# Order of the operand sums around block 7, and a raw buffer of its own for the last weight pair, in an attention and two-MLP kernel

### What does this kernel compute?

```python
# q, k, v: (4, 8, 768, 64); chunks of 32 queries, each on 8 memory keys and 56 neighbours
a = softmax(q_c @ k_full.T / 8)
x = (a @ v_full) laid out as (3072, 512)
def _moe_ref(x, w_in, w_out):            # w_in (512, 2048), w_out (2048, 512)
    h = x @ w_in
    g = h * np.cos(h)
    return g @ w_out
def _moe2_ref(x, w1, w2, w3, w_out):     # w1..w3 (512, 768), w_out (768, 512)
    h = np.maximum(np.maximum(x @ w1, x @ w2), x @ w3)
    return h @ w_out
```

### Which lines change?

The sums of weight pair 5 move from block 7 to block 6, and so do the sums of g unit 0, whose load is issued earlier. The raw data of weight pair 7 get a buffer of their own in space that attention has left, so that pairs 6 and 7 are both loaded around the start of block 7; their sums stand in block 7, at f = 7 and f = 14. The high and low parts of pair 5 and of g units 0 to 2 stand a few steps earlier in block 7, and those of pair 7 one unit earlier in the second stage. No work is added or left out.

```diff
--- before.py
+++ after.py
@@ -151,6 +151,11 @@
         prob = work[:, 8448:9984].rearrange("p (j a r k) -> p j a r k", j=NSUB, a=PAIRS, r=2)
         raw_w = raw_at(work[:, 9984:11776])
 
+        raw_w_last = raw_at(work[:, 7424:9216])
+
+        def raw_w1(p):
+            return raw_w_last if p == FPAIRS - 1 else raw_w
+
         graw = [raw_at(work[:, 3840 + RAWCOLS * i:3840 + RAWCOLS * (i + 1)]) for i in range(2)]
         y11, y12, y21, y22, p5_kept = [work[:, 7424 + 512 * i:7424 + 512 * (i + 1)] for i in range(5)]
 
@@ -232,7 +237,7 @@
         h_done, u_copied, turns_done = sem("h_done"), sem("u_copied"), sem("turns_done")
         r_done, sin_done, square_done, g_done = sem("r_done"), sem("sin_done"), sem("square_done"), sem("g_done")
         g_stored = sems("g_stored", 3)
-        w1_landed, w1_sums, w1_high, w1_ready = sem("w1_landed"), sem("w1_sums"), sem("w1_high"), sem("w1_ready")
+        w1_landed, w1_sums, w1_high, w1_ready = sems("w1_landed", 2), sem("w1_sums"), sem("w1_high"), sem("w1_ready")
         g_landed, g_sums, g_high, g_ready = sems("g_landed", 2), sem("g_sums"), sem("g_high"), sem("g_ready")
         unit_done = sem("unit_done")
         whole_done = {p: sem(f"whole{p}_done") for p in ORDER1[:-1]}
@@ -328,8 +333,9 @@
                 if n >= 2:
                     sp.wait_ge(g_ready, n - 1)
                 else:
-                    sp.wait_ge(pv_done, SUBS)
                     sp.wait_ge(qk_done, SUBS)
+                    if n:
+                        sp.wait_ge(pv_done, SUBS)
                 sp.dma_start(graw[n % 2][:, 0:4, :].rearrange("p (k j) c -> p k (j c)", k=2),
                              g_dram[2 * p:2 * p + 2, :, 2 * HALF * b:2 * HALF * (b + 1)].rearrange("k p c -> p k c"))\
                   .then_inc(g_landed[n % 2], 16)
@@ -414,9 +420,11 @@
             load_qk(3 * NSUB)
             for n in range(2 * NSUB + 1, SUBS):
                 load_v(n)
+                if n == SUBS - 3:
+                    load_g(0)
                 if n + 3 < SUBS:
                     load_qk(n + 3)
-            for n in range(4):
+            for n in range(1, 4):
                 load_g(n)
             for n in range(UNITS1):
                 if n % FPAIRS == 2 and n > 2:
@@ -487,13 +495,15 @@
                     .then_inc(g_stored[i % 3], 16)
 
             def load_w1(p):
-                if p:
+                if p == FPAIRS - 1:
+                    pool.wait_ge(o_ready, SUBS)
+                elif p:
                     pool.wait_ge(w1_ready, p)
                 else:
                     pool.wait_ge(wi_ready, NF)
                 for k in range(2):
-                    pool.dma_start(raw_w[:, k:4:2, :], w1_in[2 * p + k, :, 512:1024].rearrange("p (i c) -> p i c", i=2))\
-                        .then_inc(w1_landed, 16)
+                    pool.dma_start(raw_w1(p)[:, k:4:2, :], w1_in[2 * p + k, :, 512:1024].rearrange("p (i c) -> p i c", i=2))\
+                        .then_inc(w1_landed[p // (FPAIRS - 1)], 16)
 
             def load_w2(u):
                 if u == 0:
@@ -559,9 +569,10 @@
                     load_w1(t)
                 if t == 5 and p == 6:
                     load_w1(5)
-                if t == 7 and p == 3:
+                if t == 6 and p == 7:
+                    load_w1(7)
+                if t == 7 and p == 0:
                     load_w1(6)
-            load_w1(7)
             load_w2(0)
             sums_w2(0)
             load_w2(1)
@@ -908,7 +919,7 @@
                     act.wait_ge(h_done, FPAIRS * (p + 2))
                 elif p == 7:
                     act.wait_ge(h_done, TILES)
-                act.activation(operand(p)[:, 0, :, :], raw_w, ACT.Copy, scale=-2 * PI).then_inc(w1_high, 1)
+                act.activation(operand(p)[:, 0, :, :], raw_w1(p), ACT.Copy, scale=-2 * PI).then_inc(w1_high, 1)
 
             def high_g(n, part):
                 act.wait_ge(g_sums, 4 * n + 2 * part + 2)
@@ -1018,15 +1029,15 @@
                     if 1 <= t < 6 and f == 10:
                         high_w1(t - 1)
                     if last:
-                        if f == 2:
+                        if f == 0:
                             high_w1(5)
-                        elif f == 6:
+                        elif f == 4:
                             high_g(0, 0)
                             high_g(0, 1)
-                        elif f == 10:
+                        elif f == 8:
                             high_g(1, 0)
                             high_g(1, 1)
-                        elif f == 13:
+                        elif f == 12:
                             high_g(2, 0)
                             high_g(2, 1)
             cosine(TILES - 1)
@@ -1035,7 +1046,7 @@
                 b, i = divmod(n, FPAIRS)
                 if n == 0:
                     high_w1(6)
-                elif n == 3:
+                elif n == 2:
                     high_w1(7)
                 if i == FPAIRS - 1:
                     act.wait_ge(whole_done[1], b + 1)
@@ -1179,8 +1190,8 @@
                                          op1=ALU.mult).then_inc(g_done, 1)
 
             def sums_w1(p):
-                dve.wait_ge(w1_landed, 32 * p + 32)
-                r = raw_w
+                dve.wait_ge(w1_landed[p // (FPAIRS - 1)], 32 * p + 32 if p < FPAIRS - 1 else 32)
+                r = raw_w1(p)
                 dve.tensor_tensor(r[:, 5, :], r[:, 0, :], r[:, 2, :], ALU.subtract).then_inc(w1_sums, 1)
                 dve.wait_ge(w1_sums, 4 * p + 1)
                 dve.tensor_tensor(r[:, 2, :], r[:, 2, :], r[:, 3, :], ALU.add).then_inc(w1_sums, 1)
@@ -1192,7 +1203,7 @@
             def low_w1(p):
                 dve.wait_ge(w1_high, p + 1)
                 w = operand(p)
-                dve.scalar_tensor_tensor(out=w[:, 1, :, :], in0=raw_w, scalar=-2 * PI, in1=w[:, 0, :, :].bitcast(F32),
+                dve.scalar_tensor_tensor(out=w[:, 1, :, :], in0=raw_w1(p), scalar=-2 * PI, in1=w[:, 0, :, :].bitcast(F32),
                                          op0=ALU.mult, op1=ALU.subtract).then_inc(w1_ready, 1)
 
             def sums_cols(r, done, base):
@@ -1320,40 +1331,39 @@
                             if t < NBLK - 2:
                                 shift(n + NSUB + 2)
                             x_low(n + 2)
-                    if 1 <= t < 6 and f == 5:
+                    if 1 <= t < 7 and f == 5:
                         sums_w1(t - 1)
+                    if t == 6 and f == 9:
+                        sums_g(0)
                     if 1 <= t < 6 and f == 14:
                         low_w1(t - 1)
                     if last:
                         if f == 0:
-                            sums_w1(5)
+                            sums_g(1)
                         elif f == 2:
-                            sums_g(0)
+                            low_w1(5)
                         elif f == 4:
-                            low_w1(5)
-                            sums_g(1)
-                        elif f == 8:
                             low_g(0, 0)
                             low_g(0, 1)
+                        elif f == 7:
+                            sums_w1(6)
+                        elif f == 8:
+                            low_g(1, 0)
+                            low_g(1, 1)
                         elif f == 10:
                             sums_g(2)
                         elif f == 12:
-                            low_g(1, 0)
-                            low_g(1, 1)
-                        elif f == 14:
-                            sums_w1(6)
-                        elif f == 15:
                             low_g(2, 0)
                             low_g(2, 1)
+                        elif f == 14:
+                            sums_w1(7)
             gated(TILES - 1)
 
             for n in range(UNITS1):
                 b, i = divmod(n, FPAIRS)
                 if n == 0:
                     low_w1(6)
-                elif n == 2:
-                    sums_w1(7)
-                elif n == 4:
+                elif n == 3:
                     low_w1(7)
                 if n and n + 2 < UNITS1:
                     sums_g(n + 2)
```

### What did one profiled run look like?

The page is one execution under the profiler, slowest core; times in us unless marked ns, Lnnn a source line. Parts: engine busy times, 40 slices in busy tenths (PEclk is TensorE's granted clock), DMA queues, the critical chain, the costliest instruction groups (busy, mean ns, idle before and its releaser), DMA issues.

```text
span 1001.7 us, 18402 instructions
## 1 busy us (share of the span) xinstructions
PE 962.1 (96%) x7564; PEld 933.3 (93%) x7564; DVE 675.9 (67%) x926; ACT 516.0 (52%) x689; POOL 210.2 (21%) x231
## 2 busy tenths in 40 slices
PE   5989999999999999999999999999999999999998
PEld 4878889898989899989999999999999999999998
DVE  4355666566665568997998989866736546577761
ACT  1586786867778788333433334543323224444441
POOL 3341111112121212100100000662100000584610
PEclk6799999999999999999999999999999999999999
DMA  9983656574653434443445434432020031324532
GB/s 223 227 212 101 185 149 187 145 201 129 192 165 111 149 131 155 149 145 125 149 145 172 148 106 133 140 120 92 32 95 32 33 127 48 121 95 146 192 116 84
DMA packets 65395, 135.41 MB, mean 135 GB/s; under 512 B 5920, under 2 KB 27424, under 8 KB 65312
## 3 DMA queue, kind: packets, MB, share of 16 engines
q1 hardware_dynamic: 54944, 98.58, 34.2%
q0 software_dynamic: 10368, 35.66, 10.8%
HBM read 87.03 MB, written 47.19 MB: 134 GB/s over the span
## 4 chain that ended last, share of the span: by engine, by line
PE 73%; ACT 10%; DVE 9%; DMA 4%; issue 3%; POOL 1%; SPq 1%; DVEq 0%; ACTq 0%
PE ps L595 23%; PE ps L597 22%; PE ps L596 22%; PE ps L611 2%; DVE work L1178 2%; ACT work L901 2%; PE ps L636 2%; DVE units L1215 2%; ACT work L896 1%; ACT work L903 1%; PE ps L645 1%; DMA early_qk<-qk_in 1%; DVE ssum L1145 1%; ACT work L893 1%; ACT work L872 1%
## 5 line engine op out<-in xcount | busy, mean ns | idle before, releaser
L595 PE MATMUL ps<-units 128*128 128x384 f32 (+1 forms) x1940 | 611.1, 315 | 8.3 <-DVE units L1215 2.0
L597 PE MATMUL ps<-units 128*128 128x384 f32 (+1 forms) x1940 | 602.9, 311 | 0.0
L596 PE MATMUL ps<-units 128*128 128x384 f32 (+1 forms) x1940 | 602.6, 311 | 0.0
L595 PEld LDWEIGHTS ps<-units 128*128 128x128 f32 x1940 | 369.4, 190 | 20.2 <-issue 6.9
L596 PEld LDWEIGHTS ps<-units 128*128 128x128 f32 x1940 | 369.6, 191 | 0.0
L597 PEld LDWEIGHTS ps<-units 128*128 128x128 f32 x1940 | 369.2, 190 | 0.0
L921 ACT CAST units<-work 128x1024 fp32r<-128x1024 f32 x96 | 85.7, 939 | 123.9 <-DVE work L1201 106.6
L1076 ACT COPY work<-ps 128x384 f32<-128x384 f32 (+1 forms) x144 | 63.6, 454 | 146.9 <-PE ps L597 146.8
L1173 DVE SCALAR_TENSOR_TENSOR work<-work 128x768 f32<-128x768 f32 x64 | 62.2, 972 | 71.8 <-ACT work L896 71.8
L1215 DVE TENSOR_TENSOR units<-work,units 128x1024 fp32r<-128x1024 f32 x96 | 102.1, 1105 | 12.2 <-ACT units L921 12.2
L486 POOL DMA_DIRECT2D g_dram<-work x64 | 46.8, 731 | 291.4 <-DVE work L1178 286.7
(11 more groups left out here) (96 smaller groups left out, 845.4 us busy)
## 6 DMA issues: line engine op xcount, KB each, us to landing
g_dram<-work POOLq DMA_DIRECT2D x64, 384.0 KB, 3.3
work<-g_dram SPq DMA_DIRECT2D x48, 512.0 KB, 3.7
work<-qk_in SPq DMA_DIRECT2D x36, 384.0 KB, 5.3
work<-v_in SPq DMA_DIRECT2D x40, 256.0 KB, 5.0
work<-w_in POOLq DMA_DIRECT2D x40, 256.0 KB, 3.6
h_dram<-work SPq DMA_DIRECT2D x24, 384.0 KB, 2.9
work<-h_dram SPq DMA_DIRECT2D x18, 512.0 KB, 3.9
work<-y_dram SPq DMA_DIRECT2D x8, 768.0 KB, 6.5
```

The costliest lines, as they stand in the source:

```text
L595: pe.matmul(o, wh, mh, start=start, stop=False, skip_group_check=onto)
L596: pe.matmul(o, wh, ml, start=False, stop=False, skip_group_check=onto)
L597: return pe.matmul(o, wl, mh, start=False, stop=stop, skip_group_check=onto)
```

### How fast was the old version?

| | before |
|---|---|
| time, median of 3 runs | 1005.51 us |
| profiled execution: its time / its span | 1003.52 us / 1001.7 us |
| granted TensorE clock, mean | 0.983 |
| PE busy | 962.1 us, 96% |
| DVE busy | 675.9 us, 67% |
| ACT busy | 516.0 us, 52% |
| POOL busy | 210.2 us, 21% |

### What was predicted before the run?

The prediction took TensorE to bound the kernel. Idle time, minus 3.4 us, and clock, minus 0.6 us, summed to minus 4.0 us (0.4%), giving 1001.5 us, range 999.2 to 1004.8.

### Faster or slower?

Faster: a run takes 0.51% less time than it did.

| | before | after |
|---|---|---|
| time, median, side by side | 1004.2 us (8 runs) | 1000.95 us (8 runs) |
| ratio, 95% interval | | 0.9949 (0.993 to 0.9969) |
| profiled execution: its time / its span | 1003.52 / 1001.7 us | 1001.07 / 999.3 us |
| granted TensorE clock, mean | 0.983 | 0.991 |

The kernel is faster by 0.5%, 3.1 to 7.0 us by the interval. The ratio is not the quotient of the two medians: they lie 3.25 us apart, 0.3%, which is inside the interval. One of the eight runs before took 2384.58 us; without it the median is 1003.91 us. The predicted time, 1001.5 us, is near the median, but it counted from 1005.51 us, the median of three runs with that long one among them. The mean clock differs mostly by the first 100 us (0.85 before, 0.91 after), where the change does nothing.

What follows compares the result with a forecast made beforehand.

Steps and rivals of the forecast that it cites:

- TensorE bounds the kernel and only the waits after block 7 can be won: Block 7 has no idle TensorE; the first eight g units after it hold 4.0 us of waits that VectorE's order can give.
- the waits for the low parts of g go: First eight g units: VectorE reaches unit 4 about 3.5 us earlier, so its 1.6 us wait, part of 2.0, goes.
- The end of block 7 was to give VectorE 0.7 us: Tail of block 7: of 2.1 us of low parts taken out, ScalarE's chain leaves perhaps 0.7 us as gain.
- 0.6 us of the waits for y stay: First eight g units: TensorE also arrives about 2 us earlier, so some 0.6 us of waits for VectorE's y sums stay.
- The term of the idle time, minus 3.4 us: First eight g units after block 7: TensorE's idle time, 4.0 us of waits, falls by 3.4 us.
- The clock, minus 0.6 us: At 433 to 450 us, clock 0.90: up to 2 us may return if waits cause it; a third, 0.6 us, counted.
- The sum: Whole kernel: idle time and clock together give minus 4.0 us, 0.4%.
- The base: Whole kernel: the time before the change that the prediction counted from, 1005.51 us, a median of three runs.
- block 6 carries its new sums for free: Block 6: 3.7 us of added sums fall where VectorE idles 2.5 us at a time; TensorE should not see it.
- The way to the other side: Sums in block 6 or 7 wait for a transfer, holding VectorE's queue; TensorE waits 3 us or more; time 1008 us.

### Why was the prediction right in place and direction, and where it went wrong?

**The main cause.** VectorE is the engine that is behind in the first eight g units of the second stage, and the change takes work and a wait out of its queue there. VectorE is done with the low parts of unit 4 4.5 us earlier, and the waits of TensorE between 392 and 450 us of the profile fall from 4.0 to 1.1 us (3.7 and 0.8 us in a second profile of each kernel). The stretch that holds them, the same 504 matmuls from the end of block 7 to the twelfth g unit, took 69.18 us before and 63.66 us after. In a second profile of the kernel before it took 67.55 us, all at full clock as after the change, so 3.9 us are the waits.

Three parts add up to 3.6 of these 3.9 us. With only the early load of the last weight pair into its own buffer the stretch was 1.1 us shorter. With only the sums moved into block 6 and the new order in block 7 it was 1.7 us shorter. With the sums of the last pair put back from block 7 into unit 2 it was 0.8 us longer than after the change. The first and the third figure have 1.5 us taken off for a lower clock, and each rests on one trace. Whether the second part needs the move into block 6 at all was not tested.

**That TensorE bounds the kernel and only the waits after block 7 can be won: right.** From the 3754th to the 5600th matmul both traces took 237.9 us. They differ at the start and behind the 5600th, where the kernel before differs from itself by as much (110.5 and 113.8 us in the last part).

**That the waits for the low parts of g go: right, with VectorE's lead misjudged.** They were 2.0 us before and are none after. The end of block 7 was to give VectorE 0.7 us, as the last gated tile waits for its cosine from ScalarE, and it gave 1.64. VectorE began the low part of weight pair 6 0.57 us after ScalarE had its high part ready, and that was all to be won with ScalarE as it was. But ScalarE too came earlier: the high parts of g unit 2 (1.76 us) moved to an earlier place in its queue with the rest. Timelines of ACT, before and after, the high part of pair 6:

```profile
398.81 1.69 ACT L911 ACTIVATE units<-work 128x1792 fp32r<-128x1792 f32 x1
```

```profile
398.91 1.69 ACT L922 ACTIVATE units<-work 128x1792 fp32r<-128x1792 f32 x1
```

It ended at 400.50 and 400.60 us, and the trace after runs 1.2 us later here, so that is 1.1 us earlier. The prediction took ScalarE's chain as fixed.

**That 0.6 us of the waits for y stay: too low.** 1.1 us stayed, 0.8 in the second profile. The lead removed the first of the three waits (0.3 us) and cut the second from 0.9 to 0.3 us, or to none. It left the last as it was, 0.8 us in both kernels. Between these sums TensorE has a few matmuls to do and VectorE several passes, so the last wait seems to be set by the order of work there and not by how early VectorE arrives; no run moved that order. With 1.85 us of VectorE work put back, the waits were 0.9 and 0.8 us.

**The term of the idle time, minus 3.4 us: mis-sized.** By the rows of waits it was 2.9 us, since more of the waits for y stayed. By the starts of the matmuls it was 4.0 us against the first profile of the kernel before (5.5 less 1.5 of lower clock) and 3.9 us against the second. The step that failed is the price of a wait: the prediction took what its row says. Timeline of PE before, around one wait:

```profile
437.94 0.28 PE L596 MATMUL ps<-units 128*128 128x256 f32 x1
438.06 0.28 PE L597 MATMUL ps<-units 128*128 128x256 f32 x1
439.25 0.39 PE L595 MATMUL ps<-units 128*128 128x256 f32 x1 [0.92 <-DVE work L1374]
439.48 0.28 PE L596 MATMUL ps<-units 128*128 128x256 f32 x1
```

The idle time is 0.92 us, since it counts from the end of the matmul before, 0.28 us after its start. Without a wait the next one would have started 0.12 us after it. The starts lie 1.19 us apart in place of 0.12, and the next ones 0.23 in place of 0.12: 1.18 us lost, 0.26 us more than the row. Of six waits two are left; four times 0.26 is 1.0 us, and with the 2.9 us of the rows that makes 3.9.

**The clock, minus 0.6 us: mis-sized, and of another kind than thought.** In the two profiled executions it was 1.5 us: before had 3.4 us at 1.2 GHz behind the waits, after none. But the kernel before, profiled again with nearly the same waits, had full clock there too. It is a cost that some executions have. Of eight traces of this and the related kernels, four of the six with 1.7 us of waits or more had it and neither of the two with less, which is a hint and no proof. The Trainium skill, page "TensorE: Matmul & The Clock Gate", section "Part 1: The HAM clock gate (the "warmup" mystery)", has the clock gated by how busy the array was lately, at a phase that is not tied to the kernel, so that one kernel differs from run to run; the two profiles of the kernel before agree with that.

**The sum and the base.** The sum was minus 4.0 us, and the ratio, 0.9949 (0.993 to 0.9969), stands for 5.1 us (3.1 to 7.0). The 3.9 us of waits alone would give 0.9961, and the unchanged kernel after, run again, gave 0.9965 (0.994 to 0.9989). Both intervals hold 0.9961, so no further cause is needed, and none is excluded below 3 us; what share of the ratio is the clock stays open. The base was too high besides: 1005.51 us against 1004.2 us in the runs side by side, 1.3 us. That the predicted 1001.5 us lies near the measured median of 1000.95 us is in part luck: of the sum's two terms one was too small and the other is not a property of the kernel, and the base was off by a third of the whole sum.

**That block 6 carries its new sums for free: right.** Between 320 and 365 us TensorE waited 1.6 us for VectorE and 0.3 us for ScalarE, in the trace before and in the trace after. **The way to the other side**, that VectorE's queue stands still on a transfer for those sums, did not come about: in the trace after, the sums of weight pair 5, of g unit 0 and, as the first act of block 7, of g unit 1 follow the work ahead of them with no wait. The first pass of each in the timeline of DVE:

```profile
340.04 0.42 DVE L1195 TENSOR_TENSOR work<-work 128x256 f32<-128x256 f32 x1
...
349.69 0.42 DVE L1210 TENSOR_TENSOR work<-work 128x256 f32<-128x256 f32 x1
...
363.85 0.42 DVE L1210 TENSOR_TENSOR work<-work 128x256 f32<-128x256 f32 x1
```

### What carries over to other kernels?

Where a stage begins with an engine that is behind, look for what of its queue can be done in the stage before, and for a load that waits only for a shared buffer: they were worth 1.7 and 1.1 us here, and nearly added. Ask of every engine in such a chain whether the change moves its work too. Price a wait of a pipelined engine from start to start and not by the idle time of its row: by the 0.26 us above, six short waits of 4.0 us in all cost some 5.6. Profile the same kernel twice before a lower clock is counted as its property.

### What did the runs show of the hardware?

The lower clock was absent from a second profile of the same kernel: 108 and 120 matmuls started in the same 17 us, at 0.90 and 1.00 of full clock. It cost about 1.5 us: the same 16 matmuls took 3.38 us at half clock and 1.92 us at full clock. Near 922 us, six of eight traces have the same wait of TensorE of 2.0 us, and only three of them have the half clock behind it.

VectorE's sums take twice as long while GpSimd makes sums of its own. Timelines before, first of POOL, then of DVE:

```profile
424.15 0.74 POOL L515 TENSOR_TENSOR work<-work 128x256 f32<-128x256 f32 x1 [2.84 <-DMA work<-w_in]
```

```profile
423.81 0.42 DVE L1199 TENSOR_TENSOR work<-work 128x256 f32<-128x256 f32 x1
424.26 0.91 DVE L1201 TENSOR_TENSOR work<-work 128x256 f32<-128x256 f32 x1
```

One pass took 0.91 us in place of 0.42. VectorE lost about 2 us in all beside the four sums that GpSimd makes for a weight pair, in the very units in which VectorE is behind. The Trainium skill, page "SBUF — State Buffer", section "SBUF: two separate sides", says that VectorE with two inputs in SBUF and GpSimd lock a shared pair of ports against each other for a whole instruction; these rows agree. The change moves the collision (to 417 us) and doesn't remove it. Whether GpSimd's sums at a later place would gain time was not tried.
